# Gated linear attention and two MLPs on one core: clip and search of log r dropped, the flag read from the chunk sums

## The edit

The pass that clips log r from below at -0.625 is dropped; the difference that gives log r is written to AR, where the clipped copy stood, and the scan reads it there. The pass that searches the least log r of the whole tile is dropped too; in its place, in step 8, a search reads the last column of each of the nine chunk sums in the tile. The flag's threshold becomes -40 for a chunk's sum instead of -0.625 for one gate.

```diff
-MIN_LOGR = -0.625
+MIN_CHUNK_LOGR = -40.0
...
                     dve.wait_ge(s["ln_one_more"], p + 1)
                     dve.wait_ge(s["ln_mag_capped"], p + 1)
-                    dve.tensor_tensor(W1[:, :], W1[:, :], W4(p)[:, :], ALU.subtract).then_inc(s["log_r"], 1)
-                    dve.wait_ge(s["log_r"], p + 1)
-                    dve.tensor_reduce(least[:, p:p + 1], W1[:, :], AXIS.X, ALU.min).then_inc(s["least_log_r"], 1)
+                    dve.tensor_tensor(AR[:, :], W1[:, :], W4(p)[:, :], ALU.subtract).then_inc(s["log_r"], 1)
...
                 if t == 6:
-                    dve.tensor_scalar(AR[:, :], W1[:, :], MIN_LOGR, None, ALU.max).then_inc(s["log_r_clipped"], 1)
-                    dve.wait_ge(s["log_r_clipped"], p + 1)
-                    dve.wait_ge(s["least_log_r"], p + 1)
+                    dve.wait_ge(s["log_r"], p + 1)
...
                     dve.tensor_scalar(W2[:, :], W2[:, :], ROUND, None, ALU.subtract).then_inc(s["turns_rounded"], 1)
+                    dve.tensor_reduce(least[:, p:p + 1], blocks(W1)[:, :, P - 1], AXIS.X, ALU.min).then_inc(s["least_log_r"], 1)
...
-            dve.tensor_scalar(found_i[0:1, 0:1], found[0:1, 1:2], MIN_LOGR, None, ALU.is_lt).then_inc(s["flag_set"], 1)
+            dve.tensor_scalar(found_i[0:1, 0:1], found[0:1, 1:2], MIN_CHUNK_LOGR, None, ALU.is_lt).then_inc(s["flag_set"], 1)
```

More of the change, by code:

```diff
@@ L221, in mixer_mlp_kernel @@
             "w3_row_stored0 w3_row_stored1 w3_row_stored2 "
-            "squares mag2 ln_mag exp_ln_mag ln_mag_capped ln_one_more log_r abs_re atan_den half_turn log_r_clipped "
+            "squares mag2 ln_mag exp_ln_mag ln_mag_capped ln_one_more log_r abs_re atan_den half_turn "
             "log_r_summed log_r_centred atan_recip atan_num atan_arg mid_decays q_decays k_decays atan_done f_column "
```

## What the kernel has to compute

```python
# attention: 4 batches, 8 heads, 768 tokens, head width 48
mag = np.sqrt(a_re * a_re + a_im * a_im)
scale = np.minimum(mag, 0.999) / (mag + 1e-06)
a_re_n, a_im_n = (a_re * scale, a_im * scale)
for t in range(S):
    S_re, S_im = ar * S_re - ai * S_im + kv, ar * S_im + ai * S_re   # kv = outer(k[t], v[t])
    y[:, :, t] = np.einsum('bhd,bhde->bhe', q[:, :, t], S_re)
# first MLP, x: 3072 x 384
h = x @ w_in                                  # 384 -> 2048
x = (h * np.clip(h + 3.0, 0.0, 6.0) / 6.0) @ w_out
# second MLP
out = ((x @ w1) * (x @ w2)) @ w3 @ w_out2     # 384 -> 1024 -> 1024 -> 384
```

## Baseline

| what | value |
|---|---|
| time, median of 3 runs | 980.99 us (979.19 to 981.7) |
| span of the profiled execution, first to last instruction | 975.6 us |
| TensorE (PE) busy | 891.4 us, 91% |
| VectorE (DVE) busy | 517.0 us, 53%, 797 instructions |
| ScalarE (ACT) busy | 431.6 us, 44% |
| GpSimd (POOL) busy | 100.1 us, 10% |
| mean granted clock of TensorE | 0.973 of full speed |

### Profiler output for the unedited kernel

How to read it: one execution, slowest core, us unless ns; L and a number is a source line. 1 busy time by engine, 2 the same in 40 slices (tenths; PEclk the granted TensorE clock), 3 DMA queues, 4 the chain that set the end, 5 groups by cost and what they waited for, 6 DMA issues and landing times.

```text
span 975.6 us, 14750 instructions
## 1 busy us (share of the span) xinstructions
PE 891.4 (91%) x5721; PEld 815.8 (84%) x5721; DVE 517.0 (53%) x797; ACT 431.6 (44%) x653; POOL 100.1 (10%) x72
## 2 busy tenths in 40 slices
PE   6954788889999898999898999999999999999996
PEld 3544687878999898999898999998888888888886
DVE  6639769769778678688687643463111111111110
ACT  5553654664575666565556322553122222222121
POOL 1012232000000000000000000001222221213121
PEclk9977799999999999999999999999999999999999
DMA  9694332353443532632731521601001010102001
GB/s 353 217 256 122 90 57 73 111 97 103 113 94 99 126 94 75 140 82 74 163 86 46 115 59 32 253 1 57 1 29 37 19 48 4 61 1 65 1 33 35
DMA packets 64473, 85.86 MB, mean 88 GB/s; under 512 B 6928, under 2 KB 50576, under 8 KB 64400
## 3 DMA queue, kind: packets, MB, share of 16 engines
q1 hardware_dynamic: 64400, 84.87, 31.5%
HBM read 45.22 MB, written 11.01 MB: 58 GB/s over the span
## 4 chain that ended last, share of the span: by engine, by line
PE 48%; DVE 19%; ACT 10%; issue 8%; SPq 8%; DMA 5%; DVEq 0%; ACTq 0%
PE hb L950 10%; PE acc L972 8%; PE hb L809 6%; PE bQ L950 5%; PE bR L950 5%; PE acc L829 5%; DMA F<-QKs 5%; PE bP L972 3%; SPq L349 2%; DVE g_sb L1272 2%; DVE gL L1225 2%; PE acc L903 2%; ACT t_sb L1058 2%; PE bQ L859 2%; DVE x_sb L1163 2%
## 5 line engine op out<-in xcount | busy, mean ns | idle before, releaser
L809 PE MATMUL hb<-xHL,winH 128*128 128x384 f32 x768 | 163.7, 348 | 10.9 <-DMA xHL<-yHL 7.6
L829 PE MATMUL acc<-gH,woutH 128*128 128x384 f32 x384 | 130.8, 341 | 18.5 <-DVE gL L1225 15.2
L809 PEld LDWEIGHTS hb<-xHL,winH 128*128 128x128 f32 x768 | 134.6, 192 | 14.0 <-DMA xHL<-yHL 8.3
L1365 POOL TENSOR_TENSOR pL<-p_sb,pH 128x512 fp32r<-128x512 f32 x48 | 67.0, 1396 | 737.5 <-ACT pH L1109 737.5
L1048 ACT CAST gH<-g_sb 128x384 fp32r<-128x384 f32 x128 | 65.8, 514 | 169.1 <-DVE g_sb L1272 169.1
L829 PE MATMUL acc<-gH,woutL 128*128 128x384 f32 x384 | 130.2, 339 | 0.0
L829 PE MATMUL acc<-gL,woutH 128*128 128x384 f32 x384 | 129.9, 338 | 0.0
L1272 DVE SCALAR_TENSOR_TENSOR g_sb<-t_sb,hb 128x384 f32<-128x384 f32 x128 | 70.9, 554 | 107.8 <-ACT t_sb L1058 102.2
L1058 ACT ACTIVATE t_sb<-hb,cst 128x384 f32<-128x384 f32 x128 | 74.1, 579 | 76.2 <-PE hb L809 76.1
L829 PEld LDWEIGHTS acc<-gH,woutH 128*128 128x128 f32 x384 | 72.9, 190 | 23.2 <-issue 21.2
L809 PE MATMUL hb<-xHL,winL 128*128 128x384 f32 x384 | 88.7, 339 | 0.0
(11 more groups left out here) (160 smaller groups left out, 1681.8 us busy)
## 6 DMA issues: line engine op xcount, KB each, us to landing
xHL<-yHL SPq DMA_DIRECT2D x48, 144.0 KB, 2.7
QKs<-in_qk_x_dram SPq DMA_DIRECT2D x8, 768.0 KB, 4.7
F<-QKc SPq DMA_DIRECT2D x16, 292.5 KB, 5.3
F<-QKs SPq DMA_DIRECT2D x16, 292.5 KB, 6.4
AR<-in_a_re_x_dram SPq DMA_DIRECT2D x8, 576.0 KB, 3.9
AI<-in_a_im_x_dram SPq DMA_DIRECT2D x8, 576.0 KB, 5.1
v_sb<-in_v_dram SPq DMA_DIRECT2D x24, 192.0 KB, 2.7
x_dram<-x_sb SPq DMA_DIRECT2D x24, 192.0 KB, 3.3
```

The lines of the kernel that those rows point to most:

```text
L809: mm = pe.matmul(o, w[:, kk * DF1 + ft * P:kk * DF1 + (ft + 1) * P], xv(u)[:, 2 * kk + part, :], start=(i == 0), stop=(i == 8))
L829: mm = pe.matmul(acc[m][:, 0:UNIT], w[:, ft * DM + m * P:ft * DM + (m + 1) * P], gg[:, (n % 3) * UNIT:(n % 3 + 1) * UNIT], start=(ft == 0 ...
L1365: pool.tensor_tensor(pL[:, (n % 3) * UNIT2:(n % 3 + 1) * UNIT2], p_sb[:, (n % 2) * UNIT2:(n % 2 + 1) * UNIT2], pH[:, (n % 3) * UNIT2:(n % ...
```

## A guess before measuring

Up to about 600 us TensorE was taken as nearly full, so only its waits ended by VectorE counted; 1.9 us for the second preparation plus 4 x 1.5 made about 8 us less: 973 us, range 967.5 to 979.5.

## Measured

Run time went down by 0.68%.

The changed kernel takes 972.88 us (971.64 to 974.9, 6 executions) against 979.67 us (976.84 to 981.7, 6 executions) of the kernel before: ratio 0.9932, 95% interval 0.9916 to 0.9949, which is 6.7 us less by that ratio (5.0 to 8.2). The forecast was 973 us. The kernel before stood at 980.99 us when the forecast was made, from three executions, and stands at 979.67 from six.

The account below looks back on a forecast made before the run.

Parts of the forecast that it names:

- the gain lies in what VectorE ends for TensorE in the first 600 us: Up to about 600 us only TensorE waits ended by VectorE count; afterwards TensorE alone sets the pace, with no gain.
- the first preparation gains nothing: First gate preparation: worth nothing, as VectorE sits idle 7.0 us further down until ScalarE's exponentials are done.
- the second preparation gains 1.9 us: Second gate preparation: counted at the full 1.9 us saved on VectorE.
- both passes lie on the chain of work that ended last: Preparations after the first: search and clip both on the last-ending chain, 1.18 and 0.77 us in the unit shown.
- four units give 1.5 us each and the rest little: Units where TensorE idles more: 4 x 1.5 us, and little else beyond the second preparation.
- The units in which TensorE waits least: About every second unit: claimed to give back at most 1 us, the others nearly the full 1.9 us.
- more overlaps with GpSimd's weight splits could eat the gain: Earlier VectorE work falling on GpSimd's splits: four overlaps of 3 us would give 985 us; slower had chance 0.05.

## Review

### Why the prediction came out right, and where its sum was wrong

The forecast was 973 us from 981, some 8 us less, and the kernel takes 972.88 us, ratio 0.9932 (0.9916 to 0.9949), 6.7 us less. That the time was hit so closely is in part luck: the kernel before came down from 980.99 us (three executions) to 979.67 (six), which made up for a gain that was put 1.3 us too high.

The main cause: the clip stood on VectorE ahead of the scans of log r, in a stretch of the MLP's units in which VectorE has no idle time, and the search stood, in five of the six preparations that run there, in front of a wait for ScalarE. Dropping both brought the first scan 0.90 us nearer to log r in these five, 0.78 of it by the clip, and 1.65 us nearer in the sixth, the preparation of unit 2, which has no such wait: 6.1 us in all. What a pass costs here is decided by its place: with the clip left in and only moved from ahead of the scans to the place of the search, the kernel gains all of it (ratio 0.9918); with the clip dropped and the search moved to the clip's place it becomes slower than before (1.0051). From log r to the first scan, by the start times in one trace of each kernel, and the timed change:

| kernel | units 3 to 7, us each | unit 2, us | in all six, us | timed, us (95%) |
|---|---|---|---|---|
| before | 10.61 | 12.23 | | |
| whole change | 9.71 | 10.58 | 6.1 less | 6.7 less (5.0 to 8.2) |
| clip dropped, search as before | 9.83 | 11.83 | 4.3 less | 2.3 less (0.9 to 3.8) |
| search replaced, clip as before | 10.50 | 11.40 | 1.4 less | 0.7 less (0.8 more to 2.3 less) |
| search replaced, clip in its place | 9.71 | 10.88 | 5.8 less | 8.0 less (6.6 to 9.5) |
| clip dropped, whole search in its place | 11.09 | 11.97 | 2.1 more | 5.0 more (3.0 to 6.9) |

The stretch gives the sign of all five. The size of the whole change and of the search alone lies within their intervals; the clip alone gave less than the stretch says, and the two moved passes changed the time by more.

- That the gain lies in what VectorE ends for TensorE in the first 600 us, and none of it in the second MLP: right. What lies behind the last unit's scores, the first MLP of the last units and the second MLP, takes 416.2 us in both traces.
- That the first preparation gains nothing, since VectorE waits for ScalarE behind it: right. That wait grew from 7.0 to 10.0 us, and with the change in the first two preparations alone the ratio was 0.9995 (0.9981 to 1.0009).
- That the second preparation gains 1.9 us: wrong. From the first unit's scores to the second's it is 67.66 us before and 67.65 us after. VectorE was done with log r early, at 76.07 us, and then stood 4.72 us until ScalarE had copied y, which itself had waited for a DMA of the earlier chunk's x. First VectorE after the change, then ScalarE:

```profile
74.71 1.36 DVE L1138 TENSOR_TENSOR AR<-W,W_early 128x1152 f32<-128x1152 f32 x1
80.79 0.69 DVE L1298 TENSOR_TENSOR yHL<-bP,yHL 128x512 fp32r<-128x512 f32 x1 [4.72 <-ACT yHL L1078]
```

```profile
80.17 0.58 ACT L1078 CAST yHL<-bP 128x512 fp32r<-128x512 f32 x1 [3.23 <-DMA xHL<-yHL]
```

- That in the units both passes lie on the chain of work that ended last, with 1.18 us for the search and 0.77 us for the clip: right for the clip, wrong for the search. This is the step that failed. The chain names one releaser at each step; behind the search stood VectorE's work on y, which ScalarE's copy would have held almost as long. In the unit from 346 us on, and so in five of the six, 1.18 of the search's 1.35 us came back as that wait, and 0.12 us was won, against 0.80 us for the clip. With the search alone replaced the kernel took 978.26 us, ratio 0.9993 (0.9977 to 1.0008). With the clip gone as well the search is worth more, as 0.9976 for the clip alone and 0.9932 for both show; the wait doesn't explain that.
- That four units give 1.5 us each and the rest little: the four were put too high, and the errors cancelled only in part. By the traces the six units gave 1.1, 0.8, 0.7, 0.5, 1.1 and -0.2 us (each stretch from one unit's scores to the next, start to end, before less after), 4.0 us in all and not 6.0; with the change in these preparations alone the timed gain is 4.9 us (0.9950, 0.9933 to 0.9967). The last one lost its gain where TensorE's clock fell, and not on VectorE, whose stretch is 0.90 us shorter there too: after the change 0.64 was granted from 484.4 to 488.4 us, at the start of that unit, where before it was 1.00 (487.6 to 491.6 us), and VectorE came to log r 11.16 instead of 9.56 us after the unit's scores. The units in which TensorE waits least gave about as much as the others. One unit, before and after (us, busy us of the engines, granted clock, DMA share, GB/s):

```profile
276.00:345.60 69.60, 65.77 (x508) 63.56 (x508) 54.14 (x89) 42.26 (x65) 0.00 (x0) 1.00 0.41 103
```

```profile
275.20:344.10 68.90, 65.56 (x508) 63.56 (x508) 52.20 (x88) 42.41 (x64) 0.00 (x0) 1.00 0.43 104
```

  VectorE has 1.94 us less to do, and the unit is 0.7 us shorter: about the clip.
- That more overlaps with GpSimd's weight splits could eat the gain: they didn't. VectorE's busy time fell by 18.9 us, the removed passes and the small search account for 8 x (1.353 + 0.752 - 0.160) = 15.6 us, so stretched operations cost 3.3 us less, not more; 3.1 us of it lies in the centring pass (13.9 to 10.8 us).
- VectorE's total is ruled out as a cause: with 10.5 us of searches put back into slots where it waits for ScalarE, the kernel took 972.63 us, as after the change.

What stays open is why the timed parts don't add up. The search alone gave 0.0007 of the time, the clip alone 0.0024, both together 0.0068 and, measured again, 0.0062. Moving the clip's 0.75 us from ahead of the scans gave 7.3 us (0.9993 to 0.9918); the intervals leave 5.2 to 9.5 us for that, so it isn't shown to be more than the 8 x 0.75 = 6.0 us that it runs.

The traces show two things that bear on it. In the preparation of unit 2 the parts don't add up either: the clip alone brought the scan 0.40 us nearer and the search alone 0.83, both 1.65. And the clock takes part of the gain back. The four units from the scores at 276 us to those at 559 us last 283.4 us before, 281.3 after (twice), 281.9 with the clip alone dropped, 282.9 with the search alone replaced, and 279.5 us with the changed kernel and the two unused searches. In five traces, those in which the clip is gone or moved there and no search was added or put ahead of the scans, the granted clock falls to 0.50 close to 486 us, at the start of the last of these units, and VectorE comes to log r 1.6 us later in it; in the others it doesn't. Whether the shorter wait ahead of the scans brings that about isn't shown.

The rest must lie ahead of that stretch, whose start comes at 273.4 to 275.2 us in the four traces that have the whole gain (the changed kernel twice, with the unused searches, and with the clip moved), at 274.9 with the clip alone dropped, at 276.5 with the change from the third preparation on, at 276.0 to 278.3 us in the three that have next to none, and at 282.3 us with the search moved ahead of the scans; the clock and the waits of TensorE differ there from execution to execution, and one profile of each kernel is too little to part them from the change.

### What to carry to other kernels

Before pricing a pass that is to be removed, look at what the next instructions on its engine wait for: if another engine holds them, the pass fills that wait, and removing it buys the difference only (here 0.12 of 1.35 us in five units of six). Check that in every unit: in the one where the pass stood elsewhere no such wait lay behind it. Then look for passes in a stretch without any idle time: moving one of them in front of the wait can be worth as much as deleting it (here 0.9918 with the clip kept), with the computation left whole. Put the experiment that way too, the same work in another place, since it separates place from amount. And time the parts both alone and together: here the sum of the parts was less than half of the whole (0.0031 against 0.0068).

### What the runs showed of the hardware

Executions of nearly the same program differ with TensorE's granted clock ahead of 280 us. Two executions of two kernels show it, first one with the change in the first two preparations alone, then one with the whole change (the unit after the second scores and the next one: us, busy us of PE, weight loads, VectorE, ScalarE and GpSimd, granted clock):

```profile
129.00:207.00 78.00, 68.20 (x472) 64.52 (x472) 59.65 (x85) 43.00 (x62) 10.15 (x3) 0.87 0.38 91
207.00:278.30 71.30, 68.07 (x530) 65.88 (x531) 54.57 (x92) 41.13 (x65) 0.00 (x0) 0.98 0.41 100
```

```profile
128.50:204.80 76.30, 63.60 (x472) 60.37 (x472) 57.87 (x84) 42.93 (x62) 10.38 (x3) 0.96 0.39 94
204.80:274.60 69.80, 66.52 (x530) 64.40 (x530) 52.71 (x90) 41.48 (x67) 0.00 (x0) 1.00 0.41 102
```

With the same matmuls TensorE is busy 4.6 us longer in the first unit where 0.87 was granted than where 0.96 was. In the execution with 0.87 nine matmuls ran from 187 to 191 us, and the granted clock was 0.62 there and 0.50, 1.2 GHz, from 191 to 195 us; in the other, nine ran from 184.8 to 188.8 us, and the clock stayed at 1.00 up to 204.8 us. Of the 3.2 us by which these two units differ, what the change did and what the clock did can't be parted. Two executions of the changed kernel itself had 0.93 and 0.96 granted in this unit and were busy 64.9 and 63.6 us, yet the unit lasted 76.5 and 76.3 us: of 1.3 us more of busy TensorE 0.2 us came out as time.

A pass of VectorE and a split of GpSimd that overlapped held each other up here, and which of the two paid changed with the order of their starts. Before, GpSimd's split began at 73.27 us and took 3.46 us, and VectorE's scaling at 73.70 took 3.64 instead of 0.75. After, VectorE's subtraction started at 74.71 us, 0.04 us ahead of the split, and kept its 1.36 us, and the split took 4.60:

```profile
73.27 3.46 POOL L407 TENSOR_TENSOR winL<-winL_raw,winH 128x1536 fp32r<-128x1536 f32 x1 [16.01 <-ACT winH L403]
73.70 3.64 DVE L1135 TENSOR_SCALAR W<-W 128x1152 f32<-128x1152 f32 x1
```

```profile
74.75 4.60 POOL L407 TENSOR_TENSOR winL<-winL_raw,winH 128x1536 fp32r<-128x1536 f32 x1 [16.26 <-ACT winH L403]
```

The Trainium skill, in SBUF — State Buffer, section Who interferes with whom, says of VectorE's two-port modes that whoever issues first gets the pair of ports that VectorE shares with GpSimd for the whole instruction, and that the other fully blocks. Both traces agree, with 2.9 us lost by VectorE in the one and 1.1 us by GpSimd in the other: each time the later one ended about its own length after the earlier (VectorE 0.61 us after GpSimd, GpSimd 3.28 us after VectorE). In which mode VectorE's two operations ran no trace here shows. VectorE won nothing by going first, since it then waited 4.72 us for ScalarE.
